# Attention, routed experts and a dense layer: expert 0 first, rows that carry token and gate, results kept by rank

**Trace summary.** One profiled execution on the slowest core, in us unless ns is written; L12 is line 12 of the kernel. 1 busy time (PEld: TensorE's weight loads), 2 busy tenths in 40 slices (PEclk: granted clock), 3 DMA queues, 4 the chain that ended last, 5 costly groups with the idle time before them and its releaser, 6 DMA issues.

```text
span 1167.6 us, 17935 instructions
## 1 busy us (share of the span) xinstructions
PE 1099.3 (94%) x6226; PEld 912.5 (78%) x6227; DVE 426.1 (36%) x1054; ACT 386.0 (33%) x754; POOL 127.2 (11%) x155
## 2 busy tenths in 40 slices
PE   6999999945999999999977999999999999999998
PEld 4777777624888998899966887887887887887886
DVE  4545555584122233222336333223323223323222
ACT  3555555513112233211433442222222222222222
POOL 4000000028100012000214231000000100000000
PEclk9999999966999999999998999999999999999999
DMA  7565560537931215111112002001000100000000
GB/s 242 162 204 175 169 207 11 218 106 280 401 114 36 72 36 180 59 49 36 36 62 65 1 20 81 10 1 47 27 1 36 36 0 36 0 0 36 1 1 36
DMA packets 44419, 95.92 MB, mean 82 GB/s; under 512 B 7376, under 2 KB 11472, under 8 KB 43856
## 3 DMA queue, kind: packets, MB, share of 16 engines
q1 hardware_dynamic: 40368, 82.14, 20.9%
q0 software_dynamic: 4000, 13.11, 3.4%
HBM read 54.35 MB, written 40.89 MB: 82 GB/s over the span
## 4 chain that ended last, share of the span: by engine, by line
PE 89%; DVE 3%; DMA 2%; ACT 2%; POOL 1%; issue 1%; POOLq 0%; SPq 0%; DVEq 0%; ACTq 0%
PE banks L1405 21%; PE banks L1391 21%; PE banks L1340 13%; PE banks L1353 12%; PE banks L1205 7%; PE banks L1167 5%; PE banks L1186 5%; DMA w_raw<-in_w 2%; PE banks L1292 1%; PE banks L1328 1%; PE banks L1378 1%; PE banks L1216 1%; DVE g_lo L1134 1%; DVE g L1131 1%; ACT relu L737 1%
## 5 line engine op out<-in xcount | busy, mean ns | idle before, releaser
L1131 DVE SCALAR_TENSOR_TENSOR g<-relu,banks 128x512 f32<-128x512 f32 x96 | 66.1, 688 | 286.1 <-ACT relu L737 286.1
L737 ACT ACTIVATE relu<-banks,three 128x512 f32<-128x512 f32 x96 | 66.1, 689 | 294.2 <-PE banks L1391 294.2
L1405 PE MATMUL banks<-w_out_hi,g_hi 128*128 128x512 f32 x384 | 152.7, 398 | 2.9 <-DVE g_lo L1134 2.9
L1391 PE MATMUL banks<-yt_hi,w_in_hi 128*128 128x512 f32 x384 | 149.5, 389 | 1.5 <-DVE yt_lo L1113 1.5
L1405 PE MATMUL banks<-w_out_lo,g_hi 128*128 128x512 f32 x384 | 149.8, 390 | 0.0
L1405 PE MATMUL banks<-w_out_hi,g_lo 128*128 128x512 f32 x384 | 149.7, 390 | 0.0
L1391 PE MATMUL banks<-yt_hi,w_in_lo 128*128 128x512 f32 x384 | 149.5, 389 | 0.0
L1391 PE MATMUL banks<-yt_lo,w_in_hi 128*128 128x512 f32 x384 | 149.4, 389 | 0.0
L1340 PE MATMUL banks<-xe_hi,w_hi 128*128 128x256 f32 x448 | 128.8, 287 | 6.2 <-DVE xe_lo L1065 4.3
L1340 PE MATMUL banks<-xe_lo,w_hi 128*128 128x256 f32 x448 | 127.7, 285 | 0.0
L1340 PE MATMUL banks<-xe_hi,w_lo 128*128 128x256 f32 x448 | 127.6, 285 | 0.0
(11 more groups left out here) (189 smaller groups left out, 1624.0 us busy)
## 6 DMA issues: line engine op xcount, KB each, us to landing
qk_raw<-in_qk_t SPq DMA_DIRECT2D x16, 778.0 KB, 5.7
w_raw<-in_w SPq DMA_DIRECT2D x24, 512.0 KB, 12.3
x_sorted<-zeros SPq DMA_DIRECT2D x20, 512.0 KB, 7.0
xe<-x_sorted SPq DMA_DIRECT2D x14, 512.0 KB, 4.0
y_sorted<-ye SPq DMA_DIRECT2D x14, 512.0 KB, 3.0
v_raw<-in_v SPq DMA_DIRECT2D x16, 384.0 KB, 8.2
x_plain<-x_all SPq DMA_DIRECT2D x4, 1536.0 KB, 13.0
out_y<-od SPq DMA_DIRECT2D x6, 1024.0 KB, 4.3
```

What stands on the lines that cost most here:

```text
L737: nc.scalar.activation(relu3[:, j % 2, :], bank[j % 2][:], ACT.Relu, bias=three[:]).then_inc(f_relu, 1)
L1131: nc.vector.scalar_tensor_tensor(g6[:, j % 2, :], relu3[:, j % 2, :], 6.0, bank[j % 2][:], ALU.min, ALU.mult).then_inc(g6_ready, 1)
L1391: last = nc.tensor.matmul(bank[j % 2][:], w[:, c, j * P:(j + 1) * P], y[:, p, c, :], start=n == 0, stop=n == 3 * KC - 1)
L1405: last = nc.tensor.matmul(bank[4 + r][:], g[:, j % 2, r * P:(r + 1) * P], w[:, j, :], start=j == 0 and n == 0, stop=j == J2 - 1 and n == 2)
```

**Starting point.**

| what | us |
|---|---|
| time, median of three runs | 1170.47 |
| the profiled execution's own time | 1169.48 |
| its span in the trace | 1167.6 |
| TensorE matmuls busy | 1099.3 (94% of the span) |
| VectorE busy | 426.1 (36%) |
| ScalarE busy | 386.0 (33%) |
| GpSimd busy | 127.2 (11%) |

**Task.**

```python
x = attention(q, k, v)            # 4 sinks + window of 128; x: 3072 tokens x 512
logits = x @ w_gate + modality_bias[modality_id]           # 8 experts
e_idx = argmax(logits, 1); gate_w = softmax(logits)[e_idx]
for e in range(8):                                          # F = 1024
    mask = e_idx == e
    y[mask] = gate_w[mask, None] * (relu(x[mask] @ w1[e]) @ w2[e])
h = y @ w_in                                                # 2048 wide
out = (h * clip(h + 3, 0, 6) / 6) @ w_out
```

**Modification.** It has these parts. Expert 0 always gets at least one tile (`iota_n[:, 0, 0]` is -1), so its weights are loaded during attention and split during gating: the high parts by ScalarE, one chunk of weights per gating chunk, the low parts by GpSimd. The rows that are scattered to `x_sorted` carry two more columns, token number and gate. The two gathers of tile 0's rows stand ahead of all 24 scatters, where four scatters stood ahead of them, and the gates of tile 0 are gathered from `gate_plain` after twelve scatters. Expert results are multiplied by their gate as they leave PSUM and are stored to `y_ranked` by their rank in the sorted list without the padding of tiles. The dense layer reads blocks of 512 ranks with one plain DMA each; the first block is read again in every expert tile. Each output block is scattered by token number with four indirect DMAs on GpSimd. `x_plain` is stored during attention, and the gating weights are prepared there. The load of `w_in` moves behind tile 0.

```diff
-    x_sorted = nc.dram_tensor("x_sorted", [SLOTS + TE, DM], F32, kind="Internal").ap()
+    x_sorted = nc.dram_tensor("x_sorted", [SLOTS + TE, XW], F32, kind="Internal").ap()      # XW = DM + 2
-    y_sorted = nc.dram_tensor("y_sorted", [SLOTS + TE, DM], F32, kind="Internal").ap()
+    gate_plain = nc.dram_tensor("gate_plain", [N, 1], F32, kind="Internal").ap()
+    y_ranked = nc.dram_tensor("y_ranked", [N + TE, YW], F32, kind="Internal").ap()          # YW = DM + 1
...
 # SyncE, attention
+                    if i % HALF == 1 and i > HALF:
+                        store_x(i // HALF - 1)
+                    if i == 2:
+                        load_w1(0)
+                        load_w2(0)
...
 # SyncE, experts and dense
-            sp.wait_ge(first_known, 1)
-            first_expert = sp.value_load(first[0:1, 0:1], min_val=0, max_val=NE - 1)
-            load_w1(first_expert)
-            load_w2(first_expert)
...
             sp.wait_ge(scattered, 16 * TILES)
             sp.wait_ge(xe_half, 2)
             load_rows(1)
-            sp.dma_start(w_in_raw[:], w_in_v).then_inc(wd_loaded, 16)
             with sp.Fori(0, ETILES) as k:
                 with sp.If(k < total):
+                    sp.wait_ge(y_stored, k * 16 + 16)
+                    load_ranked(0, yd_first)
...
-                    sp.dma_start(y_rows[:, bass.ds(k * (TE // P), TE // P), :], ye[:]).then_inc(y_stored, 16)
+                    start = sp.value_load(starts[0:1, bass.ds(k, 1)], min_val=0, max_val=N)
+                    sp.dma_start(y_ranked[bass.ds(start, TE), :].rearrange("(r p) m -> p r m", p=P), ye[:]
+                                 ).then_inc(y_stored, 16)
...
 # GpSimd
+            nc.gpsimd.memset(iota_n[:, 0, 0:1], -1.0)
...
+            for j in range(J1):
+                split_w1(j)
+            for j in range(J1):
+                split_w2(j, 0)
             pool.wait_ge(zeroed, 16 * FILLS)
+            pool.wait_ge(gate_ready, 1)
             pool.wait_ge(slots_ready, 1)
-            EARLY = 4
+            EARLY = 0
             for t in range(TILES):
                 if t == EARLY:
                     pool.wait_ge(first_rows_ready, 1)
...
+                if t == 12:
+                    pool.wait_ge(gate_stored, 16)
+                    pool.wait_ge(first_gates_ready, 1)
+                    for r in range(TE // P):
+                        nc.gpsimd.indirect_dma_start(out=meta_gate[:, r:r + 1], out_offset=None, in_=gate_plain, ...)
...
-            pool.wait_ge(y_stored, total * 16 + 16)
-            gather(0)
+            def scatter(m):
+                pool.wait_ge(token_ready, m + 1)
                 for r in range(SUB):
+                    pool.wait_ge(o_dve if r % 2 else o_act, 2 * m + r // 2 + 1)
+                    nc.gpsimd.indirect_dma_start(out=out, out_offset=bass.IndirectOffsetOnAxis(
+                        ap=token_at[:, m * SUB + r:m * SUB + r + 1], axis=0), in_=od[:, r, :], in_offset=None).then_inc(o_stored, 16)
...
 # ScalarE, gating loop
+                if i < J1:
+                    nc.scalar.copy(w1_hi[:, :, i * P:(i + 1) * P], w1_raw[:, :, i * P:(i + 1) * P]).then_inc(we_high, 1)
+                elif i < 2 * J1:
+                    nc.scalar.copy(w2_hi[:, i - J1, :], w2_raw[:, i - J1, :]).then_inc(we_high, 1)
...
 # VectorE, ahead of the slots
+            dve.wait_ge(exp_ready, 1)
+            link(nc.vector.reduce_sum(r_one[:, 2], r_tok[:, 1], AX.X))
+            link(nc.vector.tensor_scalar(r_one[:, 5], r_one[:, 2], 1e-9, None, ALU.add))
+            link(nc.vector.reciprocal(gate[:], r_one[:, 5]))
+            nc.vector.tensor_copy(x_all[:, :, :, DM + 1], gate[:].rearrange("p (b u) -> p b u", b=NB)).then_inc(gate_ready, 1)
...
 # VectorE, end of an expert tile
-                    nc.vector.tensor_copy(ye[:, 1, :], bank[5][:]).then_inc(y_dve, 1)
+                    nc.vector.tensor_copy(ye[:, :, DM], meta_id[:, bass.ds(2 * k, 2)])
+                    nc.vector.tensor_scalar(ye[:, 1, 0:DM], bank[5][:], meta_gate[:, bass.ds(2 * k + 1, 1)], None, ALU.mult).then_inc(y_dve, 1)
...
 # TensorE, first block of the dense layer
-                    pe.wait_ge(yd_gated, m + 1)
+                    if isinstance(m, int) and m == 0:
+                        pe.wait_ge(yd_first, total * 16)
+                        pe.wait_ge(xe_low, total * 2 + 2)
+                    else:
+                        pe.wait_ge(yd_loaded[p], half * 16)
```

More of the change, by code:

```diff
@@ L68, in attention_to_experts_program @@
         plan = keep("plan", [P, 6 * ETILES + 1], I32)
-        first = keep("first", [P, 1], I32)
-        first_rows = keep("first_rows", [P, TE // P], I32)
+        starts = keep("starts", [P, ETILES], I32)
+        meta_id = keep("meta_id", [P, 2 * ETILES + 2])
+        meta_gate = keep("meta_gate", [P, 2 * ETILES + 2])
+        token_at = keep("token_at", [P, TILES], I32)
+        yd_even = keep("yd_even", [P, SUB, YW])
+        first_rows = keep("first_rows", [P, TE // P], I32)
+        first_gates = keep("first_gates", [P, TE // P], I32)
+        raw = ExitStack()
+        w1_raw = raw.enter_context(nc.sbuf_tensor("w1_raw", [P, KC, F1], F32))
+        w2_raw = raw.enter_context(nc.sbuf_tensor("w2_raw", [P, J1, DM], F32))
+        ye = raw.enter_context(nc.sbuf_tensor("ye", [P, TE // P, YW], F32))
         a = ExitStack()
@@ L188, in sd @@
             return d.enter_context(nc.sbuf_tensor(name, shape, dt))
+        yd_odd = sd("yd_odd", [P, SUB, YW])
+        od = sd("od", [P, SUB, DM])
+        relu3 = sd("relu3", [P, 2, T2])
+        g6 = sd("g6", [P, 2, T2])
+        g_hi = sd("g_hi", [P, 2, T2], F32R)
+        g_lo = sd("g_lo", [P, 2, T2], F32R)
+        sd("below", [P, KC * F1 + J1 * DM + TE // P * YW - SUB * YW - SUB * DM - 8 * T2])
+        yd = (yd_even, yd_odd)
         w_in_lo = sd("w_in_lo", [P, KC, F2], F32R)
@@ L251, in attention_to_experts_program @@
         wg_split = sem("wg_split")
+        wg_step = sem("wg_step")
+        gate_stored = sem("gate_stored")
+        first_gates_ready = sem("first_gates_ready")
+        gate_loaded = sem("gate_loaded")
+        starts_known = sem("starts_known")
         xt_used = sem("xt_used")
@@ L258, in attention_to_experts_program @@
         counted = sem("counted")
-        first_known = sem("first_known")
+        gate_ready = sem("gate_ready")
+        meta_ready = sem("meta_ready")
+        token_ready = sem("token_ready")
         slots_ready = sem("slots_ready")
@@ L291, in attention_to_experts_program @@
         wd_out_low = sem("wd_out_low")
-        yd_first = [sem(f"yd_first{r}") for r in range(SUB)]
-        yd_loaded = sem("yd_loaded")
-        yd_gated = sem("yd_gated")
+        yd_first = sem("yd_first")
+        yd_whole = sem("yd_whole")
+        yd_loaded = [sem("yd_loaded0"), sem("yd_loaded1")]
         yd_turned = sem("yd_turned")
@@ L331, in turn_bank @@
         def turn_bank(m, c):
-            return bank[2 + c] if isinstance(m, int) and m == 0 else bank[2 + c % 2]
+            return bank[(2, 3, 6, 7)[c]] if isinstance(m, int) and m == 0 else bank[2 + c % 2]
         w_in_v = w_in.rearrange("(c p) f -> p c f", p=P)
@@ L376, in zero_rows @@
             def zero_rows(rows, r):
-                sp.dma_start(rows[:, bass.ds(2 * r, 2), :], zeros[:].rearrange("p (r m) -> p r m", r=2)).then_inc(zeroed, 16)
+                w = rows.shape[2]
+                sp.dma_start(rows[:, bass.ds(2 * r, 2), :], zeros[:, 0:2 * w].rearrange("p (r m) -> p r m", r=2)).then_inc(zeroed, 16)
             def fill(r):
-                zero_rows(*((x_rows, r) if r < X_FILLS else (y_rows, r - X_FILLS + N // TE)))
+                zero_rows(*((x_rows, r) if r < X_FILLS else (y_rows, r - X_FILLS)))
             def all_keys_head(n, b, h):
@@ L387, in all_keys_head, with load_w1, load_w2, store_x @@
                 sp.dma_start(a_v[:], v[n, :, :, :]).then_inc(a_loaded, 16)
+            def load_w1(expert):
+                for c in range(KC):
+                    sp.dma_start(w1_raw[:, c, :], w1[expert, c * P:(c + 1) * P, :].rearrange("(o p) f -> p (o f)", o=1)
+                                 ).then_inc(w1_loaded, 16)
+            def load_w2(expert):
+                for j in range(0, J1, 2):
+                    sp.dma_start(w2_raw[:, j:j + 2, :], w2[expert, j * P:(j + 2) * P, :].rearrange(
+                        "(j p) m -> p j m", p=P)).then_inc(w2_loaded, 16)
+            x_tiles = x_plain.rearrange("(b u p) m -> p b u m", p=P, u=BLOCKS)
+            HALF = HB // 2
+            def store_x(b):
+                sp.wait_ge(pair_out, (b + 1) * HALF)
+                sp.dma_start(x_tiles[:, b], x_all[:, b, :, 0:DM]).then_inc(x_stored, 16)
             fits = band_fits(sp)
@@ L396, in _ @@
                 for i in range(PAIRS - 2):
-                    for r in range(2 * i, 2 * i + 2):
+                    for r in range(2 * i, min(2 * i + 2, FILLS)):
                         fill(r)
@@ L401, in _ @@
                         load_pair(i + 3)
```

(154 more changed lines are left out.)

114 lines of the change are left out of this document (49 added, 65 removed).

**After the run.** Run time went up by 2.2%.

The kernel takes 1195.9 us (median of four runs, 1195.36 to 1196.11) against 1170.4 us before: ratio 1.0217, interval 1.0199 to 1.0235. It is 25.5 us slower. The profiled execution took 1196.1 us, with a span of 1193.9 us against 1167.6 us.

The account below looks back on a forecast made before the run. TensorE was taken to bound most of the kernel. Terms -12.6 (second seam), -2 and +2 (tile 1's rows, lower clock), +5 (first-seam shift) and half a microsecond (last scatters) gave -7 us: 1163 us, 8 in 10 between 1154 and 1177.

Parts of the forecast that it names:

- the two seams around the expert tiles: Before the first and after the last expert tile: with the stretch before them, where the change acts; -7 us in all.
- Nearly the whole wait of 12.8 us at the dense layer goes, 12.6 us: Second seam: gated rows already lie in SBUF when the last tile ends, so TensorE's wait for them goes, -12.6 us.
- Little gain at the first seam, some 5 us later in all: First seam: tile 0 begins some 5 us sooner, tile 1 waits for all scatters; everything there shifts 5 us later.
- a longer gating loop: Gating, 24 chunks: sixteen get a 0.53 us weight copy on ScalarE, an estimated 5 us in all.
- tile 1's rows would be turned 3 us later: First seam: rows turned near 301 us against 302.93 us, before everything there shifts by 5 us.
- 28 issues at the pace of its 26: GpSimd's scatter chain: 26 issues took 36 us; 28 starting near 259 us put tile 1's load at about 296 us.
- The lower clock after the wait: First seam: TensorE stands still some 11 us before tile 1's rows and restarts at a lower clock, 2 us more.
- tile 1 needs the last scatter: First seam: tile 1 needs all scatters, which begin only when the row list is known, near 259 us.
- Half a microsecond for scattering the last output rows: End of the kernel: scattering the last output rows adds half a microsecond.
- The rival that was named, an empty expert 0: Expert tiles: an empty tile runs first, the first real one waits for scatters, about 1187 us; 0.22 for any slower outcome.

**Why the prediction was wrong.**

The forecast was 1163 us, 7 us faster; the kernel came out 25.5 us slower. In the traces the miss is 33 us: 14.0 us lie in tiles 1 and 2, 10.2 us between the last expert tile and the dense layer, 4.7 us behind the last results, 2.9 us in tiles 3 to 13 and 1.7 us in the first dense matmuls. Point by point:

- **The step that failed first: the forecast let the change act only at the two seams around the expert tiles and on the stretch before them, and so put the tiles themselves at nothing. The main cause of the loss is a wait inside them.** Every tile now reads the first 512 ranks again, and VectorE may not write its half of the tile's result before that read has landed. In tile 1 the read stands behind 8 MB of dense weights, 4 MB of which (`w_in`) the change moved behind tile 0: it took 24.0 us, where the median read took 5.4 us, and TensorE waited 12.5 us. With that wait moved from VectorE to SyncE, ahead of the store that it protects, the kernel took 1178.8 us instead of 1195.9; with the wait left on VectorE and the weights loaded behind the read, 1181.25 us. The re-read and the moved load are told with the change; VectorE's wait (`dve.wait_ge(yd_first, k * 16 + 16)`) is a line of it that the diff leaves out.
- **"Nearly the whole wait of 12.8 us at the dense layer goes, 12.6 us": wrong, the seam gave 2.4 us.** The rows do lie ready. What the forecast missed is that the 12.8 us hid something else: TensorE runs its expert loop 19 times and these inputs fill 14 tiles, and its five empty passes, with two reads of the plan each, lie in the 11.6 us for which it waits in the trace after the change. The loop is the same in the kernel before, where the gather of the rows covered the passes. With a test that skips them that wait is 2.9 us, the kernel took 1186.1 us, and the stretch from the last store to the first dense matmul is 5.6 us, 11.2 us shorter than before the change. So the wait for the rows was rightly seen to go, but a second one of nearly the same length lay under it.
- **"Little gain at the first seam, some 5 us later in all": right in the total, partly by luck.** The store of tile 0 came 4.8 us later, but the terms of the forecast do not add up to it one by one. It shifted everything by 5 us, most of it for a longer gating loop; the loop grew by 2.8 us and the row list was known 2.9 us later. (It read 0.48 us of ScalarE a chunk, which is only the part that lies on the chain; a whole copy took a median of 0.59 us.) By its sum tile 1's rows would be turned 3 us later than before the change; they were turned 1.0 us later (303.90 us). (Its sum was also off: 28 issues at the pace of its 26 take 39 us, which puts the load of these rows at 298 us before the shift, and not at 296.) The lower clock after the wait cost 2.3 us up to the last matmul of tile 0 (granted 0.50 from 303.9 to 308.7 us), 2 us being forecast. Another 1.5 us lie between that matmul and the store, where VectorE now also writes the token column and SyncE reads where the store begins; these the forecast did not have. Its step that tile 1 needs the last scatter, and that starting the scatters only after the row list moves it, is shown by the run with four scatters put back ahead of the gathers: 1189.55 us, 5.9 us better, of which 4.8 us lie ahead of the dense layer, and the gather itself no later. Starting the scatters later cost these 4.8 us and bought nothing.
- **"Half a microsecond for scattering the last output rows": too small, 5.2 us.** Four issues 1.27 us apart follow the last results. With plain DMAs instead, which leave out the permutation of the rows, 2.8 us of it went; the other 2.4 us lie behind the landing of the last DMA, and no run explains them.
- **The tiles 2 to 13 lost 4.7 us that the forecast did not have.** 1.8 us of it is tile 2 behind the stall, and a plain tile takes 23.9 us where it took 23.7. At most changes of tile up to 514 us the chain now passes through VectorE, where it writes the token column, then its gated half, then reads the plan before the next `h_lo`; that this makes the loss is argued from the trace, no run isolates it.
- **The first dense matmuls took 1.7 us longer, which the forecast did not have either.** Their granted clock was 0.61 (1.00 before); the cause is open.
- **The rival that was named, an empty expert 0, did not occur.** Expert 0 has 1567 tokens in these inputs, and 14 tiles are stored before and after. The kernel did come out slower, for which 0.22 had been given, but by another way.

With three of these undone or mended together (the wait on SyncE, the empty passes skipped, four scatters ahead) the kernel took 1166.1 us, 0.9965 of the kernel before (interval 0.9952 to 0.9979), where the forecast had 1163 us for the change as it stood.

**What to carry to other kernels.**

A wait belongs on the engine whose action it protects: put on a compute engine that runs its program in order, it holds all that stands behind it, and one late transfer becomes a stall of TensorE. Before an expected gain is booked for a wait that ends on one releaser, ask what else the waiting engine does in the same time; empty passes of a loop sized for the worst case can fill it. When a large load is moved, look at which small transfer with a waiter will now queue behind it.

**What was not expected of the hardware.**

The first twelve dense matmuls took 4.8 us in the changed kernel and 3.0 us in the run with the wait on SyncE, after TensorE had stood idle for about 11.5 us in both. The windows over these stretches show the granted clock in the column behind the busy times, first of the changed kernel, then of that run:

```profile
642.90:647.70 4.80, 4.80 (x14) 3.82 (x15) 3.04 (x2) 1.73 (x5) 4.34 (x3) 0.61 0.02 3
```

```profile
627.50:630.60 3.10, 3.10 (x14) 2.57 (x15) 2.92 (x2) 1.81 (x5) 3.10 (x3) 1.00 0.03 5
```

In the first the clock was mostly at the lower of its two levels, in the second at the upper one throughout, with the same work before and the same idle time. The kernels with later dense weights and with plain output DMAs also had 4.6 to 4.8 us there, those with skipped passes and with four scatters ahead 3.0 us. All three edits together took longest, 5.5 us at a granted clock of 0.50, after only 2.9 us of waiting at the turned block. So neither the edit nor the length of the wait sorts them. Each kernel has one trace, and the four runs with skipped passes lie in two pairs (1184.4 and 1184.9, 1187.3 and 1187.7 us), so it may differ from one execution to the next. What decides it stays open; in the traces it is worth 1.7 to 1.8 us of what the wait on SyncE, the skipped passes and the four scatters each seem to gain.
